# Attention by whole tiles: twelve transposes in one line, values three tiles behind the scores

## The diff under test

The attention loop goes by whole tiles. In iteration i, PE computes both halves of the scores of tile i, then both mixes of tile i - 3, then twelve transposes of tile i - 2 in one line. These fill three banks of four transposes: banks 4 and 5, and bank 3, which is also one of the banks of the second half's scores. ACT copies the first bank, DVE the second; the third ("rest") is copied by ACT for even tiles and by DVE for odd ones, at the start of the next iteration. The third bank's transposes wait for all shifts of tile i, and the second half's scores wait for the copy of that bank. DVE copies mixed values once for each tile. There are six buffers of probabilities instead of four, and one of transposed probabilities for a whole tile. The values' buffer moves into room that weights use later, so the last load of w_out waits for the last mix.

```diff
-T_BACK, PV_BACK, MIX_BACK = 3, 4, 5
-PZ = 4
+T_BACK, V_BACK = 2, 3
+REST = 2
+PZ = 6
...
-        SCORES, TURN, MIXED = (bank[0:2], bank[2:4]), bank[4:6], bank[6:8]
+        SCORES, TURN, MIXED = (bank[0:2], bank[2:4]), (bank[4], bank[5], bank[3]), bank[6:8]
...
+        def turned_bank(u, i, eng):
+            if i < REST:
+                after(eng, s["pv_done"], QUADS * (2 * u - 1 + i))
+            else:
+                after(eng, s["pv_done"], QUADS * 2 * u)
+            return probsT[:, DM * i:DM * i + DM], TURN[i][:, :]
...
             load_weights(3, "in")
+            sp.wait_ge(s["pv_done"], QUADS * NG)
             load_weights(3, "out")
-            sp.wait_ge(s["pv_done"], QUADS * NG)
...
 # ACT
             def attention(i):
-                g, turned = stage(i, 0), stage(i, T_BACK)
-                for h in range(HG):
-                    if g is not None:
-                        exps(g, h)
-                    if h == 0 and turned is not None:
-                        turned_out(turned)
+                t, turned, rest = stage(i, 0), stage(i, T_BACK), stage(i, T_BACK + 1)
+                if rest is not None and rest % 2 == 0:
+                    turned_rest(rest)
+                for half in range(2):
+                    for h in range(HG):
+                        if t is not None:
+                            exps(2 * t + half, h)
+                        if half == 1 and h == 0 and turned is not None:
+                            turned_first(turned)
...
 # DVE
-                g, done, turned, mixed = (stage(i, lag) for lag in (0, 1, T_BACK, MIX_BACK))
-                if mixed is not None:
-                    mixed_out(mixed)
-                if g is not None:
-                    for h in range(HG):
-                        shift(g, h)
-                        if g == 1 and h == 0:
-                            first_denominators()
-                if done is not None:
-                    denominators(done)
-                if turned is not None:
-                    turned_out(turned)
+                t, before, mixed, turned, rest = (stage(i, lag) for lag in (0, 1, V_BACK, T_BACK, T_BACK + 1))
+                if rest is not None and rest % 2 == 1:
+                    turned_rest(rest)
+                for h in range(HG):
+                    if h == PAIRS and before is not None:
+                        denominators(2 * before + 1)
+                    shift(2 * t, h)
+                for h in range(HG):
+                    shift(2 * t + 1, h)
+                    if t == 0 and h == 0:
+                        first_denominators()
+                if mixed is not None:
+                    mixed_out(mixed)
+                denominators(2 * t)
+                if turned is not None:
+                    turned_second(turned)
...
 # PE, scores
                 after(pe, s["shifted"], HG * (g - 1))
+                if half == 1:
+                    after(pe, s["pt_rest"], t - T_BACK)
...
 # PE, turn of a whole tile
+            def turn(u):
+                for n in range(2 * PAIRS * KB):
+                    half, m, b = n // (PAIRS * KB), n // KB % PAIRS, KB - 1 - n % KB
+                    i, o = P * n // DM, P * n % DM
+                    if n % (PAIRS * KB) == 0:
+                        pe.wait_ge(s["scaled"], HG * (2 * u + half + 1))
+                    if o == 0:
+                        after(pe, s[("pt_first", "pt_second", "pt_rest")[i]], u)
+                    if i == REST and o == 0:
+                        pe.wait_ge(s["shifted"], HG * min(2 * (u + T_BACK) + 2, NG))
+                    end = pe.transpose(TURN[i][:, o:o + P], probs[:, (2 * u + half) % PZ, m, b].rearrange("p r n -> p (r n)"), ident)
+                    if o + P == DM:
+                        end.then_inc(s["pt_done"], 1)
...
             def attention(i):
-                g, turned, mixed = stage(i, 0), stage(i, T_BACK), stage(i, PV_BACK)
-                if g is not None:
-                    scores(g)
-                if turned is not None:
-                    if turned == 0:
-                        pe.wait_ge(s["cst_in"], 16)
-                    turn(turned)
-                if mixed is not None:
-                    mix(mixed)
+                t, mixed, turned = stage(i, 0), stage(i, V_BACK), stage(i, T_BACK)
+                scores(2 * t)
+                scores(2 * t + 1)
+                if mixed is not None:
+                    mix(2 * mixed)
+                    mix(2 * mixed + 1)
+                if turned is not None:
+                    if turned == 0:
+                        pe.wait_ge(s["cst_in"], 16)
+                    turn(turned)
...
             for f in range(BEGUN):
                 first_product(0, f)
+                if f < V_BACK:
+                    mix(2 * (NT - V_BACK + f))
+                    mix(2 * (NT - V_BACK + f) + 1)
                 if f < T_BACK:
-                    turn(NG - T_BACK + f)
-                mix(NG - PV_BACK + f)
+                    turn(NT - T_BACK + f)
```

More of the change, by code:

```diff
@@ L173, in build @@
         bias_late, _, place = at("bias_late", [P, 2, H, KW], F32, place)
-        probsT, _, place = at("probsT", [P, 2, PAIRS, KB * P], F32, place)
+        probsT, _, place = at("probsT", [P, 2 * PAIRS * KB * P], F32, place)
+        v_sb, _, place = at("v_sb", [P, VR, BLOCKS, HG * D], F32, place)
         assert place <= A_W + 16 * CHUNK
@@ L180, in build @@
         probs, _, place = at("probs", [P, PZ, PAIRS, KB, 2, HQ], F32, A_GS + 2 * 4 * CT)
-        assert HG * KW == 2 * CT and place == A_ROWS + 2 * 4 * CT
-        v_sb, _, place = at("v_sb", [P, VR, BLOCKS, HG * D], F32, place)
-        assert place <= A_G_END
+        assert HG * KW == 2 * CT and place <= A_G_END
         def probs_of(g, h):
@@ L248, in build @@
             qk_in0 qk_in1 qk_in2 qk_in3 qk_in4 qk_in5 qk_in6 qk_in7 qk_first q_second v_in0 v_in1 v_in2 v_in3 base_first base_rest base_seam bias_done
-            scores_done shifted exp_done den_step den_first scaled pt_done pt_act pt_dve pv_done xt_copied
+            scores_done shifted exp_done den_step den_first scaled pt_done pt_first pt_second pt_rest pv_done xt_copied
             win_in0 win_in1 win_in2 win_in3 wout_in0 wout_in1 wout_in2 wout_in3 w_hi w_hi_early w_lo_early w_lo xt_split_h xt_split_l
@@ L276, in stage @@
         def stage(i, lag):
-            return i - lag if 0 <= i - lag < NG else None
+            return i - lag if 0 <= i - lag < NT else None
+        def turned_bank(u, i, eng):
[4 more added lines that the diff above has]
+            return probsT[:, DM * i:DM * i + DM], TURN[i][:, :]
         DOUBLES = (1, 2, 4)
@@ L598, in exps, with turned_first, turned_rest @@
                                      accum_out=sums[:, g % PZ, h, 0:1]).then_inc(s["exp_done"], 1)
[L600 to L605, removed]
-            def attention(i):
-                g, turned = stage(i, 0), stage(i, T_BACK)
-                for h in range(HG):
-                    if g is not None:
-                        exps(g, h)
-                    if h == 0 and turned is not None:
-                        turned_out(turned)
+            def turned_first(u):
+                act.wait_ge(s["pt_done"], (REST + 1) * u + 1)
+                out, turned = turned_bank(u, 0, act)
+                nc.scalar.activation(out, turned, ACT.Copy).then_inc(s["pt_first"], 1)
+            def turned_rest(u):
+                act.wait_ge(s["pt_done"], (REST + 1) * (u + 1))
+                out, turned = turned_bank(u, REST, act)
+                nc.scalar.activation(out, turned, ACT.Copy).then_inc(s["pt_rest"], 1)
+            def attention(i):
+                t, turned, rest = stage(i, 0), stage(i, T_BACK), stage(i, T_BACK + 1)
[7 more added lines that the diff above has]
+                            turned_first(turned)
             def split_upper(c, half):
@@ L670, in _ @@
                 load_keys(act, t, 0, KD, f"qk_in{t}" if t else "qk_first")
-            for i in range(NG):
-                if i == NG - 12:
+            for i in range(NT):
+                if i == NT - 6:
                     act.wait_ge(s["list_written"], 16)
@@ L677, in _ @@
                 if f < T_BACK:
-                    turned_out(NG - T_BACK + f)
+                    turned_first(NT - T_BACK + f)
+                    if (NT - T_BACK + f) % 2 == 0:
+                        turned_rest(NT - T_BACK + f)
                 if f == BEGUN - 1:
@@ L766, in shift @@
                     dve.wait_ge(s["scores_done"], QUADS * (g + 1))
-                    after(dve, s["pt_done"], 2 * (g - PZ + 1))
+                    if g >= PZ:
+                        dve.wait_ge(s["pt_done"], (REST + 1) * ((g - PZ) // 2) + REST + g % 2)
                 if g == 2 and h == 0:
@@ L797, in denominators @@
                 nc.vector.reciprocal(rden[:, z, lo:HG], rsum[:, z, lo:HG]).then_inc(s["den_step"], 1)
[L799 to L811, removed]
@@ L813, in attention, with turned_second, turned_rest @@
```

(48 more changed lines are left out.)

## The computation

```python
scores = q @ k.T / sqrt(64) - slope_h * |i - j|        # seen: 0 <= i - j < 128
attn = exp(scores - max); attn = attn / (attn.sum() + 1e-9)
x = (attn @ v) as rows of 512                          # 2304 rows
h = x @ w_in                                           # 512 -> 2048
g = where(h >= 1, h, where(h <= -1, 0, (h + 1) ** 2 / 4))
x = g @ w_out                                          # 2048 -> 512
# then rows with x @ w_skip > 0 go through one of 8 experts; the others stay
```

## The kernel as it stood

| | |
|---|---|
| time, median of 3 | 506.84 us (506.79 to 508.59) |
| the profiled execution | 507.7 us, span 506.1 us |
| PE busy | 493.4 us (97%) |
| PEld busy | 434.0 us (86%) |
| DVE busy | 352.1 us (70%) |
| ACT busy | 215.1 us (43%) |
| POOL busy | 222.3 us (44%) |
| chain of work that ended last | PE 94%, DMA 2%, POOL 1%, DVE 1%, issue 1% |

### One profiled run, no edit

How to read it: one execution, slowest core, us unless ns; L and a number is a source line. 1 busy time by engine, 2 the same in 40 slices (tenths; PEclk the granted TensorE clock), 3 DMA queues, 4 the chain that set the end, 5 groups by cost and what they waited for, 6 DMA issues and landing times.

```text
span 506.1 us, 11506 instructions
## 1 busy us (share of the span) xinstructions
PE 493.4 (97%) x4029; PEld 434.0 (86%) x4029; DVE 352.1 (70%) x1045; ACT 215.1 (43%) x578; POOL 222.3 (44%) x292
## 2 busy tenths in 40 slices
PE   7899999999999999999999999999999999999995
PEld 4677777988998999989999899998899998999983
DVE  5899899646633788745888448884478864588842
ACT  5899899646524222334222342223422233322222
POOL 4879999843322233324333343333423332433333
PEclk9999999999999999999999999999999999999999
DMA  8377776930000200021000210002010002100021
GB/s 302 95 220 234 231 246 198 329 133 0 1 1 15 111 1 1 1 62 62 0 0 0 62 62 0 0 0 62 0 62 0 0 6 56 64 1 2 0 65 66
DMA packets 19294, 34.80 MB, mean 69 GB/s; under 512 B 2721, under 2 KB 3745, under 8 KB 19249
## 3 DMA queue, kind: packets, MB, share of 16 engines
q1 hardware_dynamic: 18304, 33.35, 20.7%
q10 hardware_dynamic: 432, 0.79, 0.5%
q0 software_dynamic: 512, 0.08, 0.1%
HBM read 25.47 MB, written 8.74 MB: 68 GB/s over the span
## 4 chain that ended last, share of the span: by engine, by line
PE 94%; DMA 2%; POOL 1%; DVE 1%; issue 1%; SPq 1%; ACT 0%; DVEq 0%; ACTq 0%
PE bank L1113 14%; PE bank L1115 13%; PE bank L1114 13%; PE bank L1217 13%; PE bank L1218 13%; PE bank L1216 13%; PE both L1170 6%; PE bank L1146 5%; PE bank L1135 4%; DMA cst<-in_cst 1%; DMA bias_late<-in_base 1%; POOL probs L448 0%; POOL bias_late L438 0%; SPq L306 0%; SPq L311 0%
## 5 line engine op out<-in xcount | busy, mean ns | idle before, releaser
L504 POOL TENSOR_TENSOR g_hl<-g_tmp,g_hl 128x384 fp32r<-128x384 f32 x96 | 119.4, 1243 | 259.7 <-ACT g_hl L649 245.5
L643 ACT ACTIVATE g_tmp<-g_tmp 128x384 f32<-128x384 f32 x96 | 50.3, 524 | 209.9 <-DVE g_tmp L931 209.9
L1113 PE MATMUL bank<-xt_h,win_h 128*128 128x384 f32 x384 | 130.0, 339 | 0.4 <-issue 0.4
L1115 PE MATMUL bank<-xt_h,win_l 128*128 128x384 f32 x384 | 129.5, 337 | 0.0
L1114 PE MATMUL bank<-xt_l,win_h 128*128 128x384 f32 x384 | 128.9, 336 | 0.0
L1218 PE MATMUL bank<-wout_h,g_hl 128*128 128x512 f32 x288 | 113.6, 395 | 0.0
L1217 PE MATMUL bank<-wout_l,g_hl 128*128 128x512 f32 x288 | 113.5, 394 | 0.0
L1216 PE MATMUL bank<-wout_h,g_hl 128*128 128x512 f32 x288 | 112.6, 391 | 0.0
L931 DVE TENSOR_SCALAR g_tmp<-bank 128x384 f32<-128x384 f32 x96 | 53.0, 552 | 72.4 <-PE bank L1115 71.6
L842 DVE CUSTOM_DVE_ANT_0 both<-x_rows_sb,gates 128x512 f32<-128x512 f32 x90 | 96.6, 1114 | 0.0
L936 DVE TENSOR_TENSOR g_tmp<-bank,g_tmp 128x384 f32<-128x384 f32 x96 | 53.6, 558 | 50.7 <-ACT g_tmp L643 50.7
(11 more groups left out here) (85 smaller groups left out, 444.5 us busy)
## 6 DMA issues: line engine op xcount, KB each, us to landing
v_sb<-in_v SPq DMA_DIRECT2D x18, 256.0 KB, 3.1
q_sb<-in_q SPq DMA_DIRECT2D x17, 256.0 KB, 3.4
x_rows<-x_rows_sb SPq DMA_DIRECT2D x5, 769.5 KB, 5.7
k_sb<-in_k SPq DMA_DIRECT2D x15, 256.0 KB, 4.5
out<-x_rows_sb SPq DMA_DIRECT2D x5, 768.0 KB, 3.6
gates<-in_gs_rows SPq DMA_DIRECT2D x3, 768.0 KB, 4.4
win_raw<-in_w_in SPq DMA_DIRECT2D x8, 256.0 KB, 4.6
wout_raw<-in_w_out SPq DMA_DIRECT2D x8, 256.0 KB, 4.3
```

The costliest lines, as they stand in the source:

```text
L504: nc.gpsimd.tensor_tensor(g_hl[:, f % 4, 1, :], g_tmp[:, f % 2, :], g_hl[:, f % 4, 0, :].bitcast(F32), ALU.subtract).then_inc(s["g_lo"], 1)
L1113: pe.matmul(dst, ah, bh, start=(i == 0), stop=False)
L1115: last = pe.matmul(dst, al, bh, start=False, stop=end)
```

## Forecast, written ahead of the run

PE was taken to set the pace before, with DVE and ACT nearly full; afterwards the third bank's hand-over and DVE hold tiles near 4.53 us. 506.84 - 1 + 1 gave 507.0 us, range 503.2 to 510.5.

## Timing with the edit

The kernel now needs 2.3% more time.

| | before | after |
|---|---|---|
| time, median | 508.05 us (6 runs, 506.79 to 510.04) | 519.27 us (6 runs, 517.83 to 519.97) |
| ratio after to before, 95% interval | | 1.0232 (1.0207 to 1.0257) |
| span of the profiled execution | 506.1 us | 518.3 us |
| scores of half tile 8 start | 22.03 us | 22.37 us |
| scores of half tile 12 start | 33.29 us | 39.36 us |

The kernel is slower by 2.3%. All starts are read from PE's timelines. The 12.2 us between the two spans are all there when the second products start (116.69 - 104.36 = 12.33); from there on both traces take the same time, to 0.1 us. Three stretches make up the sum but for 0.3 us: 5.7 us are lost between the scores of half tiles 8 and 12, 4.7 us in the twelve tiles from there to the first product (61.26 against 56.56 us), and 1.6 us among the first products (16.07 against 14.51 us).

The account below looks back on a forecast made before the run.

Parts of the forecast that it names:

- What PE saves: Attention's steady part: halved switches between scores and transposes bring PE to about 4.25 us a tile, 0.32 less, 5.8 over 18.
- the size of the tile: Attention's steady part: mean 4.53 us a tile, close to 4.58 before; about 1 us won over fourteen tiles.
- The first term: Tile where DVE copies the third bank first: copy, scores, mixes, transposes with switch, next scores and hand-overs take 4.45 us.
- The second term: The next tile, after the one where DVE copies the third bank first: DVE itself takes 4.6 us.
- the early wait on cst: Early attention: the gain of about 1 us was counted only over the fourteen tiles after this wait.
- The stretch of the first products: Among the first dense products: two more half tiles of values and one of turns left over, some 1.5 us of PE.
- stalls on late keys: Attention's loads of keys wait for a later mix, with less room: 0.5 us counted; 510 us if keys come late.
- My sum: Whole kernel: 506.84 - 1 + 1, about 507 us.

## Looking back

### Why the prediction was wrong

**The main cause.** The change made the kernel 2.3% slower mainly because twelve transposes in one line need a third PSUM bank, and none was free. The bank taken belongs to the second half's scores: the third group of transposes waits for the shifts of the tile whose scores PE has just computed, and the second scores of the next tile wait for the copy of that group. PE, DVE and ACT then wait for one another once in every tile, and a tile takes 5.05 us where PE has 4.26 us of work and took 4.58 before. With these two waits taken away and PE's order and the lags kept (one group of transposes written over another, its copies kept, and so a third of the transposes left out of the result), and with the load of the rest of `cst` issued earlier, the kernel took 503.1 us, a ratio of 0.9928 to the kernel before; with the load issued earlier alone it was 1.0119. The difference, 1.9 points or some 9.7 us, is the price of the third bank. The second cause is that load, with 1.1 points: the rest of `cst` is issued behind values that wait for the first tile's mixes, PE stands still for 4.80 instead of 1.85 us, and its clock falls to half. Issuing it earlier took the kernel from 519.3 to 513.0 us, some 5.7 us by the ratios to the kernel before; the kernel before gained nothing measurable from the same move (506.56 against 506.82 us). Against both stands what the whole-tile order wins where neither holds it up, 0.7 points: 1.9 and 1.1 less 0.7 are the 2.3.

**What PE saves was right.** I had reckoned that fewer switches between 64-row and 128-row matmuls bring PE from 4.58 to about 4.25 us a tile; without the two waits the trace shows 4.26. The Trainium skill's page TensorEngine Tiling (Array Packing), in its section on key properties, says that a change of tiling mode drains TensorE. The traces agree in part: in the kernel before, the weight load stood idle 0.28 us from scores to transposes and 0.17 us from transposes to mixes; in the changed one it is 0.17 us from transposes to scores, but only 0.07 us from mixes to transposes. How much of the saving a kernel can keep is another question.

**The step that failed: the size of the tile.** I had named the third bank's hand-over, but put it at 4.53 us a tile, as the mean of 4.45 and 4.6, close enough to 4.58 to call it no change; it was 5.05. The first term runs from the end of DVE's copy of that bank to DVE's first shift on the next tile's scores: scores 0.65, mixes 1.3, transposes 1.5, next scores 0.8 and 0.2 for hand-overs. Measured from the end of DVE's copy at 60.63 us it was 0.14 to the scores, 0.68, 1.47 for the mixes, 1.46, and another 1.20 from the start of the next first scores to DVE's first shift on them (as from 54.29 to 55.49): 4.95. Of the half microsecond that was missed, 0.34 lie in those last scores and the hand-overs (1.34 against 1.0), since DVE starts only when all sixteen matmuls are done, and 0.17 in the mixes. The second term, 4.6, took DVE's own work alone. It was 5.14 us from DVE's shift at 55.49 to the end of its next copy of the bank at 60.63, in good part because the second scores came late: with ACT's copy of the bank two exponentials earlier this stretch took 4.74.

**What was left out of it: the place of ACT's copy.** I had looked at DVE's copies only. ACT copies the third bank of every other tile behind three exponentials; the second scores start 1.76 us after the first instead of the 0.65 that they need. With ACT's copy two exponentials earlier most pairs of tiles took 9.70 instead of 10.09 us and the kernel 515.2 us, not 519.3 (2.8 us less by the ratios to the kernel before). It isn't all: PE's wait for DVE's copy in the other tiles grew from 0.23 to 0.63 us.

**The wait on `cst` was taken as fixed, and its change put at nothing.** I counted only the fourteen tiles "after the early wait on cst", as if that wait ended at the same time in both kernels. It ended 2.4 us later (27.08 against 24.70), and what followed ran at half the clock: the mixes took 2.81 us there and 1.55 later. The order in which SP issues its loads, and the one wait ahead of them, would have told before that this load moves.

**The smaller terms.** The stretch of the first products grew by 1.6 us; I had said 1.5. For stalls on late keys I had counted 0.5 us. The keys land in 4.1 us, and PE's one longer stop outside the ring in the steady part, 0.50 us at 75.5, has its like in the kernel before (0.69 us at 52.98); the profile names no load for either. With the load of `cst` issued earlier one stop of 0.30 us is put down to keys. So this term stayed small, but was not measured by itself. My sum was also wrong by itself: these two terms make 2 us, and I had entered 1, so it should have read about 508.

**What stayed open.** Two other places for the third bank gained nothing. In the spare halves of the banks of mixed values the third group waits for DVE's copy of those (519.8 us); written into the bank of the first group again, with the load issued earlier, it waits for ACT's copy of that group (514.4 us, against 513.0 with the load alone). In the Trainium skill's page PSUM — Partial Sum Buffer, the section on bank collisions says that two engines must not access the same bank and quadrant at the same time, and its rule is to guard PSUM by bank and quadrant, or more simply by bank; no run here shows what happens otherwise. An arrangement that computes everything and has a bank free was not found, so whether the 503 us can be had is not known. Nor is it known how the price of the bank is shared between its two waits, as no run takes away one alone.

### What to carry to other kernels

Before one puts work of several stages in one line, count the banks that the line holds at once: here a bank borrowed from a stage of the same iteration closed a ring through the other engines, and a tile then cost the ring's 5.05 us, not the matrix engine's 4.26. The ring is to be summed from start to start, with each hand-over and each copy's place in its engine's order, for every engine that takes a turn at it. And when a pipeline gets deeper, look for loads that are issued behind a wait for its last stage; what stands behind them in the queue moves as well.

### What the runs showed of the hardware

In the kernel before, a pause of 1.85 us left PE's granted clock at 1.00; in the changed one, a pause of 4.80 us ended with the clock at 0.50, and it stayed there for over four microseconds in which PE was busy. With the load issued earlier that pause was gone, and half tile 12 started 6.2 us earlier (33.19 against 39.36), so the pause cost more than its own length. In the kernel before, the removal of the short pause brought no time that could be measured (ratio 0.9985, 0.9959 to 1.0012).
